# Issuing the first half of the first weight matrix and the constants on GpSimd's queue

**Trace summary.** One profiled execution on the slowest core, in us unless ns is written; L12 is line 12 of the kernel. 1 busy time (PEld: TensorE's weight loads), 2 busy tenths in 40 slices (PEclk: granted clock), 3 DMA queues, 4 the chain that ended last, 5 costly groups with the idle time before them and its releaser, 6 DMA issues. The chain is left out here.

```text
span 1012.2 us, 18122 instructions
## 1 busy us (share of the span) xinstructions
PE 991.7 (98%) x6368; PEld 872.8 (86%) x6368; DVE 576.7 (57%) x1189; ACT 446.3 (44%) x1091; POOL 354.6 (35%) x349
## 2 busy tenths in 40 slices
PE   6989999999999999999999999999999999999998
PEld 5877899889889889889888878999898989999886
DVE  4878866666676576576676754434344444424322
ACT  5978755454454544634537433323132333323111
POOL 2656787222222222222231365133241425133241
PEclk9989999999999999999999999999999999999999
DMA  9877447000000000004006154434353533434130
GB/s 201 172 168 168 97 115 253 32 2 1 31 1 11 20 1 31 1 0 167 32 12 230 53 179 124 145 119 150 128 177 111 176 130 101 145 128 153 41 110 29
DMA packets 101285, 99.87 MB, mean 99 GB/s; under 512 B 72707, under 2 KB 73091, under 8 KB 101216
## 3 DMA queue, kind: packets, MB, share of 16 engines
q1 hardware_dynamic: 86384, 66.62, 22.4%
q0 software_dynamic: 10000, 31.15, 9.9%
q10 hardware_dynamic: 4832, 1.18, 0.6%
HBM read 80.85 MB, written 20.07 MB: 100 GB/s over the span
## 5 line engine op out<-in xcount | busy, mean ns | idle before, releaser
L1808 POOL TENSOR_TENSOR g_lo<-gate,g_hi 128x384 fp32r<-128x384 f32 x95 | 98.0, 1031 | 278.7 <-ACT g_hi L1102 278.7
L1162 ACT ACTIVATE uh_hi<-ps 128x306 fp32r<-128x306 f32 (+1 forms) x112 | 47.8, 426 | 273.9 <-PE ps L156 273.9
L155 PE MATMUL ps<-ux_lo,w_hi 128*128 128x306 f32 (+1 forms) x448 | 136.5, 305 | 0.0
L156 PE MATMUL ps<-ux_hi,w_hi 128*128 128x306 f32 (+1 forms) x448 | 136.0, 304 | 0.0
L154 PE MATMUL ps<-ux_hi,w_lo 128*128 128x306 f32 (+1 forms) x448 | 135.7, 303 | 0.0
L154 PE MATMUL ps<-x_hi,w_lo 128*128 128x384 f32 x384 | 133.6, 348 | 0.1
L1544 DVE SCALAR_TENSOR_TENSOR uh_lo<-ps,uh_hi 128x306 fp32r<-128x306 f32 (+1 forms) x112 | 53.3, 476 | 136.4 <-ACT uh_hi L1162 136.4
L156 PE MATMUL ps<-x_hi,w_hi 128*128 128x384 f32 x384 | 129.3, 337 | 0.0
L155 PE MATMUL ps<-x_lo,w_hi 128*128 128x384 f32 x384 | 129.2, 337 | 0.0
L154 PE MATMUL ps<-w_hi,g_lo 128*128 128x512 f32 x288 | 114.0, 396 | 0.5 <-DVE g_lo L1505 0.5
L156 PE MATMUL ps<-w_hi,g_hi 128*128 128x512 f32 x288 | 114.1, 396 | 0.0
(11 more groups left out here) (230 smaller groups left out, 2026.0 us busy)
## 6 DMA issues: line engine op xcount, KB each, us to landing
xT<-in_w SPq DMA_DIRECT2D x32, 1024.0 KB, 6.3
out<-table SPq DMA_DIRECT2D x18, 256.0 KB, 3.9
y_rows<-y_sb SPq DMA_DIRECT2D x6, 768.0 KB, 4.4
y_sb<-in_w_out SPq DMA_DIRECT2D x16, 256.0 KB, 3.2
q_raw<-in_q SPq DMA_DIRECT2D x40, 96.0 KB, 3.3
k_raw<-in_k SPq DMA_DIRECT2D x30, 96.0 KB, 2.9
w_raw<-in_w_in SPq DMA_DIRECT2D x4, 512.0 KB, 5.9
v_near<-in_v SPq DMA_DIRECT2D x8, 256.0 KB, 3.6
```

Of the source, the lines that this page charges most:

```text
L155: nc.tensor.matmul(psum, s_hi, m_lo, start=False, stop=False)
L156: return nc.tensor.matmul(psum, s_hi, m_hi, start=False, stop=stop)
L1162: nc.scalar.activation(u_h[0][:, f, piece_at[piece]], psH[:, f % 2, 0:PIECE[piece]], ACT.Relu).then_inc(u_hhi, 1)
L1808: nc.gpsimd.tensor_tensor(g2[1][:, f % 2, :], gate[:, f % 2, :], g2[0][:, f % 2, :], ALU.subtract).then_inc(glo_done, 1)
```

**Timings so far.**

| what | value |
|---|---|
| time, median of 3 runs (lowest to highest) | 1013.02 us (1012.8 to 1014.63) |
| profiled execution: its time, its span | 1015.18 us, 1012.2 us |
| busy over the span: TensorE, VectorE, ScalarE, GpSimd | 98%, 57%, 44%, 35% |
| DMA busy share, 20 to 30 / 50 to 60 / 80 to 90 us | 0.80 / 0.76 / 0.80 |
| granted TensorE clock, 40 to 50 / 50 to 60 / 60 to 70 / 70 to 80 us | 1.00 / 0.82 / 0.84 / 1.00 |
| start of the score matmuls of two neighbouring steps | 48.66 and 52.47 us |
| longest wait of SyncE's queue on a q or k buffer, 0 to 140 us | 1.0 us, once |
| SyncE's issue of the two constant blocks | 0.48 and 0.43 us, at 48.03 and 48.54 us |

**Computes.**

```python
# B, H, S, D = 4, 8, 576, 64; window 32, dilation 4 for heads 4..7
scores = scale * q @ k.T                      # masked to the window
attn = softmax(scores); x = (attn @ v)        # -> x: 2304 x 512
h = x @ w_in                                  # w_in: 512 x 2048
x = (h * cos(h)) @ w_out                      # w_out: 2048 x 512
# experts: top 2 of 8 by noisy gate logits
out[mask] += top2_w * (relu(x[mask] @ w1[e]) @ w2[e])
```

**Change tried.** The four loads of `w_in` pieces and the two loads of constants leave SyncE's instruction stream and enter GpSimd's. Piece 0 is issued right after GpSimd's memsets at the start, pieces 1, 2 and 3 after the normalisations of steps 1, 5 and 9, and the constants after that of step 7. Buffers, sizes and waits are the same. All the lines of the diff are shown.

```diff
@@ SyncE
-            def load_w(j):
-                if j >= TB:
-                    sp.wait_ge(wlo_done, 2 * (j - TB) + 2)
-                d, cols = w_chunk(2 * j)
-                sp.dma_start(w_raw[:, j % TB], w_in_v[:, d, cols.start:cols.start + 2 * WCH]
-                             ).then_inc(w_loaded[j % TB], 16)
...
-            load_w(0)
             load_v(0, 1)
             load_qk(NT)
             load_v(0, 2)
...
-                if s in (NT + 2, NT + 5, NT + 8):
-                    load_w((s - NT + 1) // 3)
-                if s == NT + 6:
-                    sp.dma_start(small[:], const_part("iota", "one")).then_inc(cst, 16)
-                    sp.dma_start(bf_raw[:, 0:2 * P], const_part("before", "ones")).then_inc(cst, 16)
@@ GpSimd
+            def load_w(j):
+                if j >= TB:
+                    pool.wait_ge(wlo_done, 2 * (j - TB) + 2)
+                d, cols = w_chunk(2 * j)
+                nc.gpsimd.dma_start(w_raw[:, j % TB], w_in_v[:, d, cols.start:cols.start + 2 * WCH]
+                             ).then_inc(w_loaded[j % TB], 16)
+            def load_const():
+                for to, first, last in ((small[:], "iota", "one"), (bf_raw[:, 0:2 * P], "before", "ones")):
+                    nc.gpsimd.dma_start(to, const[:, at_const[first][0]:at_const[last][1]]).then_inc(cst, 16)
...
+            load_w(0)
             for s in range(2, STEPS + 2):
                 normalise(s - 2)
+                if s in (3, 7, 11):
+                    load_w((s + 1) // 4)
+                if s == 9:
+                    load_const()
                 if s % 2 == 0 and 0 <= s - 4 < 2 * CHUNKS:
                     split_w((s - 4) // 2)
```

**Predicted.** Steady attention steps were taken as bound by compute, their stalls by SyncE's late queue, and the dense layers by TensorE. The sum was 1013.0 - 4.4 + 1.6 = 1010.2 us, 8 times in 10 between 1006.5 and 1014.5.

**Effect.** Run time stayed within half a per cent, up by 0.5%.

The changed kernel is slower: 1018.26 us (median of 5 runs, 1017.66 to 1021.77) against 1013.02 us, 5.2 us more. The ratio is 1.005, with a 95% interval of 1.0035 to 1.0065.

The account below looks back on a forecast made before the run.

Parts of the forecast that it names:

- The k rows that TensorE waits for come late: Attention: SyncE's queue issues loads one after another and is behind; 2.8 us of issues are taken off it.
- The gain: Attention: about 4.4 us of the 6.6 us of stall cost was expected to go.
- the 6.6 us that the stalls cost: Attention: 4.7 us from the step stretched by the first stall, 1.9 us from the other two.
- The long stall: Attention: the first stall stretches one step to 8.49 us, 4.7 us over a steady one, clock at 1.2 GHz.
- The hope that the clock would stay up: Attention: the clock, which falls to 1.2 GHz behind the first wait, stays up if that wait gets short.
- The start: First q, k and mask loads: 512 KB beside them take 2.3 to 3 us, about 1.6 showing as delay.
- GpSimd's own issues: Attention: they fall into a 1.9 us gap behind a normalisation and should cost about nothing.
- What lies behind attention: Dense layers behind attention: bound by TensorE, they keep the gain.
- the sum: Whole kernel: 1013.0 - 4.4 + 1.6 = 1010.2 us, with no term for the stages behind attention.
- The way to the other side: Start load delays first steps 3 us, DMA engines keep k rows late, GpSimd's issues hold normalisations: 1017 us.

**Why the prediction was wrong.**

The kernel got 5.2 us slower by the medians. The main cause is that the 4.4 us that were to be gained did not come, because the rows of k and v are late for bytes and not for issues, while two losses did come:

1. **512 KB of weights were put beside the first rows.** The first scores start at 13.60 us instead of 10.73. With the same 512 KB that early on SyncE's own queue they started at 14.33, and with the change made but this piece delayed to 14 us at 10.85 (kernels with the start of before lie between 10.73 and 12.10): it is the bytes and the moment, not the queue. Part of it comes back in later waits. Attention ends 1.6 us later in the profiled pair; over the traces at hand it ends at 108.4 to 109.1 us in four kernels with the loads of before and at 110.7 and 111.3 us in two with the changed loads, 2.4 us later by the means.
2. **Six more instructions in GpSimd's program delayed the issue of one scatter, 500 us further on, by 0.33 us.** It began 1.18 instead of 0.85 us behind the result it waits for, so that it came 0.07 us after a 2.28 us subtraction of VectorE instead of 0.26 us before it, and took 3.10 instead of 1.02 us. Six idle memsets of one column, put into the kernel before with no load changed, brought the same 3.11 us and made it 3.4 us slower (ratio 1.0032); cutting the subtraction in eight in the changed kernel brought the issue to 1.23 us and the ratio from 1.005 to 1.0013. In the profiled pair this part is 2.1 us.

Together they are 3.7 us in the profiled pair, which is the whole difference of the spans (1015.9 - 1012.2), and 4.5 us with the 2.4. The remaining 0.7 to 1.5 us of the medians are not located; the changed kernel's profiled execution was the fastest of its five. The medians of the kernels that have one part alone say that the second part is the larger: the first piece early cost 0.9 us on GpSimd's queue and 1.1 us on SyncE's, the six idle memsets cost 3.4 us, and with the second part disarmed by cutting the subtraction the changed kernel was still 1.8 us slower than before.

Point by point:

- **The k rows that TensorE waits for come late because SyncE's queue, issuing one load after another, is behind; take six issues off it and they come earlier.** This is the step that failed first. The queue was behind, but not for the number of its issues. With all issues in place and the weight pieces cut from 512 to 16 KB the dense layers began 5.4 us earlier (103.68 against 109.08 us), the longest k wait fell from 2.5 to 1.2 us and the clock did not drop. With five of the six issues taken off and all the bytes kept, attention ended at 109.12 us and one wait for k took 5.0 us. The sign was there before: among issues of 0.48 us, single ones of SyncE took 1.3 to 2.4 us, with the DMA engines 0.8 busy. What its issues took beyond 0.48 us each came to some 16.5 us in attention; with the small pieces it was 9, with five issues gone 15.
- **The gain: 4.4 of the 6.6 us that the stalls cost.** It did not come. In the changed kernel the way from the first scores to the end of attention is 97.1 us instead of 98.35, 1.25 shorter, and that is loss at the start given back. The long stall with the drop to 1.2 GHz stayed, at 9.2 us for its step against 8.5. The hope that the clock would stay up hung on a shorter first wait, and that wait did not get shorter: 2.2 us for v and 1.6 for k in the changed kernel, and one of 4.6 to 5.0 us in its three variants (first piece back, first piece late, subtraction cut), where 2.5 us stood before.
- **The start, put at 1.6 us of delay out of the 2.3 to 3 us that the first 512 KB take.** The mechanism was right. At the first scores the whole 2.9 us were lost and none was hidden, since the mask and the q rows were waited for there. That 1.6 us are left at the end of attention in the profiled pair, and 0.9 to 1.8 us by the medians above, comes from later waits that gave the rest back; that the number fits is in part luck, as no reason was given for taking a third off.
- **GpSimd's own issues fall into a gap of 1.9 us behind a normalisation and cost about nothing.** Right where it looked: they take 0.55 to 0.72 us, and 0.8 to 1.4 us of idle time are left before the next normalisation.
- **What lies behind attention is bound by TensorE and passes a gain or loss on unchanged.** This failed as well, and the sum put it at nothing. The expert stage has waits that hang on the order of GpSimd's issues and VectorE's long instructions, and there 2.1 us were lost in the profiled pair, and 3.4 us by the medians with six idle memsets alone.
- **The way to the other side, 1017 us,** was a full delay at the start, stalls set by the DMA engines, and held-up normalisations. The first two were measured. The third did not happen, and the late scatter took its place, so that it is partly luck that its time lies only 1.3 us from the measured 1018.3.

What moved the issue by 0.33 us is shown only as far as the length of GpSimd's program: with at most five loads or memsets added it stood at 0.84 to 0.85 us (four kernels; 0.93 and 0.94 with a memset right ahead of it), with six or more at 1.18 to 1.19 (five kernels). What in the fetching or issuing of the instructions makes it so was not tried. In all five the recorded start lies 0.07 to 0.08 us behind the subtraction's, which itself always starts 1.11 us behind the result; so the records don't tell how long the delay would be with no subtraction there.

**What to carry to other kernels.**

Before moving issues from one queue to another, look at how long single issues take. In this kernel issues of 1.3 to 2.4 us among those of 0.48 went with rows that were late for bytes: five issues fewer gained nothing, 2 MB fewer gained 5.4 us. Do not put a large transfer that is needed late beside the first rows that everything waits for: it cost 2.9 to 4.0 us at the first scores, on either queue, and 0.9 to 1.8 us in the end. And where GpSimd issues gathers or scatters beside long VectorE instructions that read two operands from SBUF, look which of the two begins first: a margin of 0.3 us was worth 2 us here, flipped through a change 500 us away, and was made harmless by cutting the long instruction in pieces. A change that adds instructions to an engine's program deserves a look at such places far behind it.

**What the runs showed of the hardware that was not expected.**

- A scatter's issue on GpSimd took 1.00 to 1.03 us when it began 0.17 to 0.27 us ahead of a 2.28 us VectorE subtraction from two SBUF operands, and 3.10 to 3.11 us when it began 0.07 to 0.08 us behind its start; under the same subtraction in eight pieces it took 1.23 us. Held issues ended 0.9 us behind the subtraction's end, a gather in the kernel before among them. A copy on GpSimd recorded 0.03 us ahead of such a subtraction (578.89 and 578.92 us) took 2.36 us, so an order that close can't be read off the records.
- The time from VectorE's result to that issue was 0.85 us or 1.18 us with nothing between them, and six idle memsets in GpSimd's program were enough to go from one to the other.
- Two memsets of 0.32 and 0.58 us put between the wait and the issue delayed it by less than 0.1 us: most of the 0.85 us is a latency in which GpSimd can work.
- Behind a wait of 2.81 us TensorE's matmuls of 128x512 took 0.63 us instead of 0.40 for about 5 us; behind one of 2.94 us at the same place in another kernel they did not.
- In 4 us at the start, GpSimd's queue with 144 packets (3.6 KB each) took 45.7% of the DMA engines beside two queues with 1,849 packets of some 0.25 KB, which took 57.8%. "DMA: Bandwidth & Descriptors", "Queues, rings and completion order", of the Trainium skill says that each engine takes turns between its queues, a packet at a time, which would give the queue with the large packets more bytes for each turn; the trace is in line with that, with 0.52 MB against 0.25 and 0.22, but shows neither the turns nor that the page's packets, of several descriptors each, are the ones counted here.
